# Normalising transposes of an attention kernel moved one tile later, with looser waits for what follows

## What was changed

The transposes of part 0 go from slot 2 to slot 3, those of part 1 from slot 4 to slot 5, and with them, on VectorE and ScalarE, the scaling and the high part. The low parts go from slots 3 and 5 to slots 4 and 6. The first values of the next pair (slots 4 and 7) wait for the scaling (`x_apart`) and no longer for the low part (`x_done`); the first products of the layers wait for the low parts.

```diff
-SLOT_SPREAD = {2: 0, 4: 1}
+SLOT_SPREAD = {3: 0, 5: 1}
 SLOT_WIDEN = 2
-SLOT_X = {3: 0, 5: 1}
+SLOT_X = {4: 0, 6: 1}
...
                             if j0 == 0 and par == 0 and not first:
-                                pe.wait_ge(x_done.sem, x_done.more())
+                                pe.wait_ge(x_apart.sem, x_apart.more())
...
                     pe.wait_ge(w_ready.sem, w_ready.more())
+                    pe.wait_ge(x_done.sem, x_done.more(2 * NF))
                     up(0, pair(0), h_full)
...
                     pe.wait_ge(w_ready.sem, w_ready.more())
-                    pe.wait_ge(x_apart.sem, x_apart.more(2 * PAIRS))
+                    pe.wait_ge(x_apart.sem, x_apart.more(2))
                     up(3, pair(3), h_full)
                 else:
-                    pe.wait_ge(x_done.sem, x_done.more(2))
+                    pe.wait_ge(x_done.sem, x_done.more(2 * NF))
```

## The computation

```python
q_pool = q.reshape(B, H, S // factor, factor, D).mean(axis=3)
scores = scale * np.matmul(q_pool, k.transpose(0, 1, 3, 2))
scores = scores - np.max(scores, axis=-1, keepdims=True)
attn = np.exp(scores)
attn = attn / (np.sum(attn, axis=-1, keepdims=True) + 1e-09)
x = np.matmul(attn, v)                  # (B, H, 576, 64) -> (1152, 512)
h = x @ w_in                            # 512 -> 2048
x = (np.maximum(h, 0.0) + np.log1p(np.exp(-np.abs(h)))) @ w_out
xn = x / np.sqrt(np.mean(x * x, axis=-1, keepdims=True) + 1e-06) * rms_g
g = xn @ w_gate                         # 512 -> 1536
return (g * (1.0 / (1.0 + np.exp(-g))) * (xn @ w_val)) @ w_out2
```

## Where the time went without the edit

| what | before |
|---|---|
| median of 3 runs | 701.16 us (700.75 to 707.14) |
| profiled execution: time, span | 701.0 us, 699.2 us |
| TensorE (PE) busy | 682.2 us, 98% |
| VectorE (DVE) busy | 381.3 us, 55% |
| ScalarE (ACT) busy | 370.9 us, 53% |
| GpSimd (POOL) busy | 354.7 us, 51% |
| granted TensorE clock | 1.0 |

### One profiled run, no edit

The page is one execution under the profiler, slowest core; times in us unless marked ns, Lnnn a source line. Parts: engine busy times, 40 slices in busy tenths (PEclk is TensorE's granted clock), DMA queues, the critical chain, the costliest instruction groups (busy, mean ns, idle before and its releaser), DMA issues.

```text
span 699.2 us, 12869 instructions
## 1 busy us (share of the span) xinstructions
PE 682.2 (98%) x5064; PEld 670.2 (96%) x5064; DVE 381.3 (55%) x569; ACT 370.9 (53%) x617; POOL 354.7 (51%) x372
## 2 busy tenths in 40 slices
PE   6989999999999999999999999999999999999998
PEld 6889999999999989999999999999999999999997
DVE  1899998999999885442116555302442115545401
ACT  2778878888887894553225344323554324433320
POOL 5787777777667622343443443444444352534440
PEclk9999999999999999999999999999999999999999
DMA  7246164360715111223231322325233221332211
GB/s 173 68 104 164 27 149 100 72 152 18 170 32 141 61 48 45 77 90 91 76 91 53 101 89 77 105 77 159 76 91 91 76 91 46 106 91 78 87 65 67
DMA packets 28508, 62.51 MB, mean 89 GB/s; under 512 B 3744, under 2 KB 3872, under 8 KB 28448
## 3 DMA queue, kind: packets, MB, share of 16 engines
q1 hardware_dynamic: 27008, 59.26, 30.8%
q10 hardware_dynamic: 1440, 2.43, 1.0%
HBM read 59.31 MB, written 2.36 MB: 88 GB/s over the span
## 4 chain that ended last, share of the span: by engine, by line
PE 87%; DVE 5%; POOL 4%; ACT 1%; DMA 1%; issue 1%; SPq 0%; POOLq 0%; DVEq 0%; ACTq 0%
PE ps L720 21%; PE ps L719 20%; PE ps L722 20%; PE ps L665 8%; PE ps L652 7%; PE ps L642 5%; PE ps L643 5%; DVE prob L471 3%; DMA k_raw<-in_kT 1%; POOL kt L263 1%; PE ps L675 1%; DVE big_lo L478 1%; DVE o_t L501 1%; POOL q_sum L249 1%; POOL qt_lo L253 1%
## 5 line engine op out<-in xcount | busy, mean ns | idle before, releaser
L300 POOL TENSOR_TENSOR w_lo<-k_raw,w_hi 128x512 fp32r<-128x512 f32 x136 | 179.4, 1319 | 263.1 <-ACT w_hi L321 261.0
L720 PE MATMUL ps<-xt_lo,w_hi 128*128 128x288 f32 x640 | 178.5, 295 | 0.0
L719 PE MATMUL ps<-xt_hi,w_hi 128*128 128x288 f32 x640 | 177.7, 293 | 0.7 <-DVE o_t L507 0.7
L722 PE MATMUL ps<-xt_hi,w_lo 128*128 128x288 f32 x640 | 134.7, 291 | 0.0
L321 ACT CAST w_hi<-k_raw 128x512 fp32r<-128x512 f32 x136 | 83.5, 614 | 94.9 <-PE ps L722 90.5
L720 PE MATMUL ps<-big_lo,w_hi 128*128 128x288 f32 x448 | 124.9, 295 | 0.0
L719 PE MATMUL ps<-big_hi,w_hi 128*128 128x288 f32 x448 | 123.8, 292 | 0.0
L719 PEld LDWEIGHTS ps<-xt_hi,w_hi 128*128 128x128 f32 x640 | 120.1, 188 | 0.9 <-issue 0.8
L720 PEld LDWEIGHTS ps<-xt_lo,w_hi 128*128 128x128 f32 x640 | 120.2, 188 | 0.1
L471 DVE TENSOR_SCALAR_CACHE_REDUCE prob<-ps 128x1152 f32<-128x1152 f32 x72 | 97.5, 1355 | 31.4 <-PE ps L643 28.6
L327 ACT CAST big_hi<-ps 128x512 fp32r<-128x512 f32 (+1 forms) x144 | 88.7, 641 | 28.0 <-PE ps L652 26.5
(11 more groups left out here) (67 smaller groups left out, 895.4 us busy)
## 6 DMA issues: line engine op xcount, KB each, us to landing
k_raw<-in_w_stream SPq DMA_DIRECT2D x136, 256.0 KB, 2.5
k_raw<-in_kT SPq DMA_DIRECT2D x32, 288.0 KB, 4.6
q_raw<-in_qT SPq DMA_DIRECT2D x32, 288.0 KB, 6.0
v_raw<-in_v SPq DMA_DIRECT2D x16, 288.0 KB, 7.0
out_x<-prob ACTq DMA_DIRECT2D x8, 288.0 KB, 2.5
ident<-in_eye ACTq DMA_DIRECT2D x1, 64.0 KB, 1.8
gain<-in_rms_g ACTq DMA_DIRECT2D x1, 2.0 KB, 3.9
```

The lines of the kernel that those rows point to most:

```text
L300: g.tensor_tensor(w_lo[:, s, :], w_raw[:, s, :], w_hi[:, s, :].bitcast(F32), ALU.subtract).then_inc(pool_self.sem, 1)
L719: mm(dst[:, half], wh, x_h[:, half], start=start, stop=False)
L720: mm(dst[:, half], wh, x_l[:, half], start=False, stop=False)
L722: done = mm(dst[:, half], wl, x_h[:, half], start=False, stop=stop)
```

## Timing with the edit

The edit cost 0.97% of the run time.

| | before | after |
|---|---|---|
| median of 20 runs | 701.39 us (700.58 to 707.14) | 709.51 us (707.43 to 713.81) |
| ratio | | 1.0097, 95% interval 1.0075 to 1.0119 |
| span of the profiled execution | 699.2 us | 705.8 us |
| busy: TensorE, VectorE, ScalarE, GpSimd | 682.2, 381.3, 370.9, 354.7 us | 685.4, 385.6, 372.3, 355.2 us |

The change makes the kernel slower by about 1%, by 6.6 us between the two profiled executions. The forecast was 702.2 us, with a range up to 704.0.

The account below looks back on a forecast made before the run. The prediction held TensorE and VectorE nearly even, with VectorE almost packed from tile 4's maximum to tile 7's. The saved wait became 0 to 0.4 us lost a pair, about +1.3 us over seven: 702.2 us, range 698.5 to 704.0.

Parts of the forecast that it names:

- that stretch now holds 0.42 us more, less the gap: 0.27 us later: VectorE from tile 4's maximum to tile 7's, almost packed: the added low part delays its end by 0.27 us.
- my sum had +1.3 us: Over seven head pairs: between 0 and 0.4 us slower a pair, about +1.3 us together, and no gain.
- the slack and the gap: VectorE, tile 4's to tile 7's maximum: one gap of 0.15 us; TensorE's own pace leaves 0 to 0.4 us lost a pair.
- TensorE itself reaches tile 8 at 131.43 in this pair: Next scores after tile 7's maximum: TensorE gets there at 129.96 + 1.47 = 131.43 us, so the change is about nil.
- The other pair of the forecast, at 150 us: There the chain runs through tile 7's maximum up to 162.17 us, and the full 0.4 us is lost.
- the saved wait is worth at most 3.4 us and turns into a wait for VectorE: TensorE's transposes waiting for the fold: at most seven times 0.49, 3.4 us, goes, but becomes a wait for VectorE.
- the split of the 4.4 us: TensorE's nine waits for the fold, 0.49 us each: seven put in the head pairs, two in the tail.
- the looser wait frees nothing: The next pair's first values: no time stands against their wait, so loosening it gains nothing.

## Review

### Why the forecast was wrong

Attention is worked off in pairs of heads; the pairs below are counted over the seven that have a pair before them. The stretch is the time from the start of VectorE's maximum of tile 4 to that of tile 7, the rest what is left of the pair's period.

**The cause.** The change puts the low part of part 0 (a VectorE subtraction of two SBUF operands, 128x256) behind tile 4's maximum, into the stretch of each pair in which VectorE is packed, and right beside GpSimd's splitting of the next keys and values. It took 0.42 us before and takes 1.35 to 1.56 us in six of seven pairs. In the third pair the stretch is 11.77 us instead of 10.46 us, the rest stays 20.31 us, and attention ends 6.6 us later (285.97 instead of 279.37 us); the layers behind it take 419.8 us in both profiled executions.

**The step that failed: the low part at 0.42 us, "that stretch now holds 0.42 us more, less the gap: 0.27 us later".** I took its duration from a place where GpSimd was idle (116.27 to 116.69 us, GpSimd's next operation at 117.24) and used it at a place where GpSimd was not. Side by side, GpSimd's copy of the keys ran from 121.80 to 122.96 us and the low part from 121.85 to 123.23. That the low part waits for the copy was shown by replacing only this copy, for the keys of the first head of a pair, by a fill of the same tile with zero, which took 1.06 us: the low part was 0.42 us again from the second pair on. Attention then ended 2.0 us earlier and not the expected five, since the other low part of the pair (part 1) now met GpSimd's query splits (1.02 to 1.06 us instead of 0.49 in five pairs). The Trainium skill, SBUF — State Buffer, section Who interferes with whom, says that a VectorE instruction with two SBUF inputs contends with a GpSimd instruction that reads SBUF and not with one that only writes it. By that rule the fill frees the low part and the copy does not, and the traces agree with both.

**What of the forecast was right.** The direction, and the mechanism at its own size. In the last pair no further keys are to be split and GpSimd does not interfere; there the stretch went from 10.27 to 10.72 us, 0.45 us, near the 0.42 us of the low part. Seven times that would be 3.2 us, and already outside the range that I gave; my sum had +1.3 us, and even that makes 702.5 us from the median of 701.16, and not the 702.2 that I wrote. So two terms were too small: the slack and the gap, which I let take up more than half of the 0.42 us a pair, and above all the low part itself. In the third pair the start of the fold moved from 1.40 to 2.69 us behind tile 4's maximum, 1.29 us, of which 0.96 us are the wait for GpSimd inside the operation.

**The step that TensorE itself reaches tile 8 at 131.43 in this pair, so that the change is about nil there.** Wrong: this pair's period grew by 1.31 us. I looked for VectorE's delay at one point only, the scores of tile 8 behind tile 7's maximum. It entered three tiles earlier: TensorE's transposes in slot 5 need a low part that VectorE forms behind the fold, and waited 1.21 us for it, until 124.62 us. Before the change TensorE had no wait there, only the 0.29 us for the fold. In ten kernels the third pair's rest was 20.27 to 20.35 us, whatever the stretch was (10.40 to 11.77 us), so a longer stretch reached the period in full. (The other pair of the forecast, at 150 us, had a longer chain through VectorE because an addition to the row sums met GpSimd there and took 0.67 us, not 0.30.)

**The step that the saved wait is worth at most 3.4 us and turns into a wait for VectorE.** Right in the main, but for the split of the 4.4 us. None of the nine waits lies in the tail: seven are before the transposes of part 1, 0.3 us each and about 2.1 us together, and two (1.4 and 0.9 us) before those of part 0 in the first two pairs. The wait for the fold went, and the other transposes then waited 8.6 us for VectorE instead of 1.0. With only part 1 moved, the wait for the fold fell to 1.4 us and attention still ended 1.5 us later than with the waits alone changed (280.30 against 278.83 us). With the whole change but the low part of part 0 taken out of the stretch, ahead of tile 4's maximum, it was 281.89 us.

**The step that the looser wait frees nothing.** Right: with the slots of before and only the waits changed the ratio was 1.002 (0.9999 to 1.0042).

**How the loss divides.** From the first pair's tile 4 to the last pair's it is 192.64 us after and 186.02 before, 6.62 us. The six stretches grew by 7.81 us together. The six low parts in them take 8.43 us: 2.52 us would be their own length, 5.91 us is the wait for GpSimd. The first pair's rest shrank by 1.19 us, and this is luck: before, a VectorE addition on 128x4 elements in it took 1.34 us beside GpSimd's subtraction of the values, and after it met nothing and took 0.16 us. With part 0 alone moved the kernel took 715.53 us (1.0194 of before); with only its low part moved, 708.84 us (1.0104). So the loss is part 0's. But neither figure is the price of part 0 alone: in both kernels a low part of part 1 met GpSimd as well (1.89 and 2.75 us in the first pair), and behind long waits TensorE's granted clock fell to 0.50 for some microseconds, in three pairs of the first and one of the second. That the second comes out at the loss of the whole change is chance.

**What stays open.** The medians differ by 8.1 us, the lowest times by 6.85 and the profiled spans by 6.6. The times of one kernel spread by up to 6.6 us. Two traces of the same layer code, with nothing waited for and the granted clock at 1.00, took 419.8 and 425.9 us behind attention, so the spread may lie there. Ten of twenty executions of the changed kernel were over 711 us, six of twenty of the one before over 706. Why, and whether the change shifts that share, was not found.

### What to carry to other kernels

Before an operation is moved by a tile, look at what the other engines run at its new place: the duration of a VectorE operation on two SBUF operands holds only beside a GpSimd that does not read SBUF. Such a meeting shows as a longer busy time and not as a wait, so compare min, median and max of the same shape. A small operation can pay most: an addition on 128x4 elements took 1.85 us beside a GpSimd subtraction and 0.16 us alone, and leaving all these additions out gave 0.9937 of the time before, most of it from two such meetings. And before a wait of the busiest engine is removed, add up the other engine's stretch between two fixed points of the period and look where the first engine next needs a result of it: if the stretch is packed, the wait only moves there. Removing the wait gave nothing here. Taking work out of the stretch gave little too, 0.11 us a period for 0.37 us less work, because TensorE stood right behind VectorE.

### What the runs showed of the hardware

- A VectorE subtraction with two SBUF operands that starts just after a GpSimd operation that reads SBUF ends 0.26 to 0.35 us behind that operation's end, be it a copy (1.16 us) or a subtraction (1.41 and 2.65 us). Beside a GpSimd fill it takes its own 0.42 us. The waiting is listed as busy time.
- The same happens to a VectorE addition of a constant in SBUF, which ends 0.01 to 0.04 us behind the GpSimd operation: on 128x5 elements 0.15 us where GpSimd is idle and 0.68 us where it runs, on 128x4 elements 0.16 and up to 1.86 us. The Trainium skill, SBUF — State Buffer, section Who interferes with whom, counts `tensor_scalar` among the operations that can enter a mode with two ports and contend; the trace agrees in that it grows, but no run here shows the mode.
- VectorE's maximum, which reads the scores from PSUM and writes SBUF (128x1152), took 1.34 to 1.36 us in all 72 tiles of every trace, beside every kind of GpSimd work of attention.
- It works the other way too, at a smaller size: a GpSimd copy of 128x256 that began at 129.75 us, 0.02 us after a low part of 0.49 us, took 0.74 us, against 0.41 us before.
- TensorE's granted clock fell from 1.00 to 0.50, the lower of its two levels, in five places of attention behind its first pair, each time after a wait of TensorE of 1.6 to 2.2 us; it was back at 1.00 within about 5 us. After three other waits of 1.6 us in one of these kernels it stayed at 1.00. While it was low, nine transposes took 1.97 us instead of 1.14.
